# Two waits of TensorE in a fused attention and MLP kernel: later weight loads and reordered low-part products

### Which function is being tuned?

```python
scores = scale * np.matmul(q, k.transpose(0, 1, 3, 2))     # 16 heads, 768 x 768
scores = np.where(mask, scores, -1000000000.0)             # mask: equal hash buckets of q and k
attn = softmax(scores); x = attn @ v                       # (2, 8, 768, 64) -> (1536, 512)
...
h = np.maximum(x[mask] @ w1[e], 0.0)                       # 8 experts, 512 x 1024 and 1024 x 512
out[mask] = gate_w[mask, None] * (h @ w2[e])
...
h = x @ w_in                                               # 512 x 2048
g = np.maximum(h, 0.0) + np.log1p(np.exp(-np.abs(h)))
return (g @ w_out).astype(np.float32)                      # 2048 x 512
```

### What does the change do?

The two loads of expert 0's weights move from the passes i = 2, 3 to i = 6, 7 of the same loop, in the same place in the pass (after `load_v`). In `w_out_products`, for step 0 alone, the eight products of the high part of all four token tiles come first, then the wait for `sl`, then the four products with the low part. The products are the same.

```diff
@@ -391,7 +391,7 @@
                     load_raw(i, i % 2)
                 load_v(i, i % 2)
-                if i < 4:
+                if 5 < i < 8:
                     (load_w2, load_w1)[i % 2](0)
                 if i == H + 5:
@@ -1696,6 +1696,16 @@
                 pe.wait_ge(wo_split, k + 1)
                 pe.wait_ge(sh_ready, k + 1)
+                if type(k) is int and k == 0:
+                    for t in range(TPG):
+                        cols = slice(t * P, (t + 1) * P)
+                        T.matmul(acc[t], sh[u][:, cols], woh[u][:, :], start=True, stop=False)
+                        T.matmul(acc[t], sh[u][:, cols], wol[u][:, :], start=False, stop=False)
+                    pe.wait_ge(s_ready, k + 1)
+                    for t in range(TPG):
+                        last = T.matmul(acc[t], sl[u][:, t * P:(t + 1) * P], woh[u][:, :], start=False, stop=False)
+                    last.then_inc(step_done, 1)
+                    return
                 for t in range(TPG):
```

### What did one profiled run look like?

How to read it: one execution, slowest core, us unless ns; L and a number is a source line. 1 busy time by engine, 2 the same in 40 slices (tenths; PEclk the granted TensorE clock), 3 DMA queues, 4 the chain that set the end, 5 groups by cost and what they waited for, 6 DMA issues and landing times. The chain is left out here.

```text
span 729.6 us, 13094 instructions
## 1 busy us (share of the span) xinstructions
PE 710.0 (97%) x4028; PEld 603.3 (83%) x4028; DVE 558.3 (77%) x897; ACT 488.8 (67%) x919; POOL 329.8 (45%) x303
## 2 busy tenths in 40 slices
PE   7899999999999999999999999999999999999996
PEld 4799999999998788888888878788887888878884
DVE  8789999989998676449991262688878778887874
ACT  7768788878788656469982453566566566566562
POOL 7958778789751540000000000255545745557543
PEclk9989999999999999999999999999999999999999
DMA  4811111114153268149990000232232433234221
GB/s 140 298 36 41 59 48 39 59 36 148 40 187 142 74 215 314 75 159 347 341 363 0 0 29 0 58 101 101 86 104 92 151 101 100 87 90 170 86 79 65
DMA packets 40530, 85.05 MB, mean 117 GB/s; under 512 B 5584, under 2 KB 9840, under 8 KB 40496
## 3 DMA queue, kind: packets, MB, share of 16 engines
q1 hardware_dynamic: 37776, 77.01, 31.2%
q0 software_dynamic: 2000, 6.98, 3.0%
q10 hardware_dynamic: 720, 0.64, 0.3%
HBM read 76.82 MB, written 6.68 MB: 114 GB/s over the span
## 5 line engine op out<-in xcount | busy, mean ns | idle before, releaser
L606 POOL TENSOR_TENSOR hres<-hexp,hres 128x512 f32<-128x512 f32 x46 | 59.9, 1303 | 298.3 <-DVE hres L1338 201.6
L678 ACT ACTIVATE pTh<-psA 128x384 fp32r<-128x384 f32 x192 | 83.8, 490 | 42.2 <-PE psA L1416 41.0
L966 DVE TENSOR_TENSOR pTl<-psA,pTh 128x384 fp32r<-128x384 f32 x192 | 97.9, 551 | 11.6 <-ACT pTh L678 10.2
L1410 PE MATMUL psA<-K,Q 128*128 128x384 f32 x384 | 90.9, 359 | 6.2 <-DMA K<-bits 3.3
L959 DVE TENSOR_SCALAR_CACHE_REDUCE psA<-psA 128x768 f32<-128x768 f32 x96 | 91.8, 956 | 5.0 <-PE psA L1410 5.0
L662 ACT ACTIVATE probs<-psA,negmax 128x768 f32<-128x768 f32 x96 | 87.3, 910 | 0.3 <-DVE psA L959 0.3
L877 ACT ACTIVATE habs<-psA 128x512 f32<-128x512 f32 x48 | 28.7, 598 | 79.1 <-PE psA L1689 78.9
L1244 DVE TENSOR_TENSOR wil<-rawi,wih 128x512 fp32r<-128x512 f32 x48 | 77.5, 1617 | 0.0
L609 POOL TENSOR_TENSOR hsum<-hsum,hres 128x512 f32<-128x512 f32 x46 | 69.6, 1513 | 10.1 <-POOL hres L606 8.7
L1228 DVE SCALAR_TENSOR_TENSOR hTl<-psA,hTh 128x512 fp32r<-128x512 f32 x32 | 21.9, 687 | 67.5 <-ACT hTh L783 67.5
L1707 PE MATMUL psA<-woh,sl 128*128 128x512 f32 x184 | 71.8, 390 | 1.0 <-DVE sl L1317 1.0
(11 more groups left out here) (249 smaller groups left out, 1687.4 us busy)
## 6 DMA issues: line engine op xcount, KB each, us to landing
w2s<-in_moe_w SPq DMA_DIRECT2D x9, 2048.0 KB, 8.7
w1s<-in_moe_w SPq DMA_DIRECT2D x9, 2048.0 KB, 7.9
rawi<-in_moe_w_in SPq DMA_DIRECT2D x48, 256.0 KB, 2.6
rawo<-in_moe_w_out SPq DMA_DIRECT2D x48, 256.0 KB, 2.7
raw<-in_qk SPq DMA_DIRECT2D x16, 384.0 KB, 3.0
vs<-in_v SPq DMA_DIRECT2D x16, 192.0 KB, 2.4
x_rows<-X SPq DMA_DIRECT2D x1, 1728.0 KB, 6.5
x_rows<-X SPq DMA_DIRECT2D x1, 1512.0 KB, 5.5
```

The costliest lines, as they stand in the source:

```text
L678: nc.scalar.activation(pTh[u // TPGR % 2][:, g * TPH:(g + 1) * TPH, u % TPGR * P:(u % TPGR + 1) * P], psA[2][:, g, 0:HALF].rearrange("p (t ...
L966: V.tensor_tensor(pTl[u // TPGR % 2][:, g * TPH:(g + 1) * TPH, cols], psA[2][:, g, 0:HALF].rearrange("p (t n) -> p t n", t=TPH), pTh[u // ...
L1410: last = T.matmul(psA[u % 2][:, h, 0:HALF], qs[par][:, cols], ks[par][:, h * HALF:(h + 1) * HALF], start=start, stop=not start)
```

### What were the times without the change?

| what | value |
|---|---|
| time, median of 3 runs | 736.38 us (735.57 to 736.69) |
| profiled execution's own time | 731.37 us, span 729.6 us |
| PE busy | 710.0 us (97%) |
| DVE busy | 558.3 us (77%) |
| ACT busy | 488.8 us (67%) |
| POOL busy | 329.8 us (45%) |
| granted TensorE clock, 20 to 30 us, 30 to 40 us, 40 to 50 us | 1.00, 0.69, 0.97 |
| v of head 6 asked for (SP queue) | at 66.13 us |
| first scores of head 5 (PE) | at 78.28 us |
| first use of expert 0's w1 and w2 tiles | 245.4 us and 240.6 us (ACT) |

### Did it help?

New time over old: 0.9938, so faster.

| | before | after |
|---|---|---|
| median of 6 runs | 737.76 us (735.57 to 739.05) | 732.72 us (732.04 to 733.24) |
| profiled execution's own time | 731.37 us | 733.24 us |
| its span | 729.6 us | 731.4 us |

The kernel is 5.0 us faster; the ratio is 0.9938 with a 95% interval of 0.9919 to 0.9958. The two traces say the opposite: the span after is 1.8 us longer. That is a warning about the trace of before. Its execution took 731.37 us, while none of the kernel's six timed executions took less than 735.57 us, and none of the 44 timed beside the experiments less than 734.94 us. The trace of after is from an execution that lies among the timed ones.

What follows compares the result with a forecast made beforehand. TensorE, busy 97% of the span, was taken to bound the kernel. Gains of 5.8 us at head 2's rows and 0.4 us at step 0 sum to 6.2 us, giving 730.2 us, range 729.0 to 733.2 us.

Steps and rivals of the forecast that it cites:

- The main cause: Attention, head 2's first scores: K's hash-bit rows, queued behind w1's 2 MB load, leave TensorE idle 3.30 us.
- The term of 5.8 us: Attention, head 2: moving both loads removes the 3.30 us wait and 2.52 us of slow clock, 5.8 us together.
- the low-clock stretch: TensorE, 34.95 to 40.80 us: low granted clock makes instructions take 5.85 instead of 3.33 us; 2.52 us to gain.
- No new wait at the new place: Heads 5 and 6: rows behind the moved loads arrive in time, with some 2 us left before head 5.
- The 9.7 us: Queue ahead of head 5's rows: one load alone, issued near 66.5 us, should be through in about 9.7 us.
- Step 0 of the MLP: High products cover TensorE's 1.1 us wait, but VectorE's `sl` of step 1 lets only about 0.4 us survive.

Runs made afterwards that it cites:

- a copy of the kernel before: The kernel before with one more register operation per expert on each engine, which costs nothing; 737.03 us, ratio 0.9983 to the kernel before.
- a copy of the changed kernel: The changed kernel with one more register operation per expert on each engine; 732.42 us, ratio 0.9926 to the kernel before.

### Why was the prediction right, and what it missed?

The forecast was 730.2 us, 6.2 us below before, with a range of 729.0 to 733.2 us; measured were 732.72 us and 5.0 us, near the upper end of the range.

- **The main cause: the 2 MB load of w1 stood on the queue right in front of the hash-bit rows of head 2.** This was right. With the two loads moved alone the kernel took 732.67 us against 737.03 us for a copy of the kernel before, and with the load of w1 moved alone, and w2's left where it was, 732.68 us. TensorE's wait of 2.5 to 3.3 us for those rows, and the stretch at the lower clock behind it, are gone in both. The prediction held both loads to be the cause; moving w1's alone brings all of the gain. Whether w2's, still under way when w1's was issued, made the wait longer was not run: the rows landed 11.3 to 12.0 us after the issue of w1's load with w2's ahead of it, and 10.6 to 11.0 us after the issue of a load that stood alone.
- **The Trainium skill** (DMA: Bandwidth & Descriptors, Queues, rings and completion order) says that on each DMA engine the descriptors of a queue are consumed in ring order. The traces agree: the rows, asked for last at 26.31 to 29.29 us, landed at 34.71 us with the load issued at 22.69 us ahead of them, 1.1 us after that load had landed, and held up nothing when it was not ahead.
- **The term of 5.8 us was mis-sized.** It was the prediction's sum of the wait (3.30 us) and the low-clock stretch behind it (2.52 us), both from one execution. In two other executions with the old loads the same place cost 4.5 and 4.1 us: waits of 2.75 and 2.49 us, and a granted clock of 0.50 for 3.4 us in each, where the execution of before had it for 6.8 us (33.8 to 40.6 us). Moving the loads alone measured 4.4 us. So the path was right and its price too high: it was read off one execution, and the wait with the fall of the clock behind it differs from one to the next.
- **No new wait at the new place** was right, with less room than was said. The prediction let one load be through in 9.7 us and left some 2 us before head 5's scores. The 9.7 us was the time of a load itself, and the rows land behind it: they landed 10.9 us after the load's issue (60.66 to 71.58 us), 0.8 us ahead of the scores at 72.42 us. With the loads in passes 4 and 5, where 10.8 us lie between the load's issue and the need, head 3 waited 0.38 us and the kernel took 733.49 us.
- **Step 0 of the MLP**: the prediction said that of a 1.1 us wait only 0.4 us would survive, since VectorE's low part for step 1 comes no earlier. The mechanism was right: the wait in step 0 vanished and one of 0.79 us stood in step 1. What survived is 0.18 us in the traces; the whole change was 0.25 us faster than the loads alone, which is within the noise of those medians. The prediction compared the time when VectorE's low part was ready with the time of its use, 0.38 us later. It left out that TensorE started 0.06 us after VectorE was done and that the product behind the wait took 0.50 us against 0.39 us; 0.38 - 0.06 - 0.11 = 0.21 us is near what was measured. With the low products last in step 1 as well, the kernel took 731.50 us, 0.7 to 0.9 us less than a copy of the changed kernel.
- **What the prediction did not look at**: the profiled execution of before took 731.37 us while its timed ones took 735.57 us and more. It lacked a pause of some 7 us in the gathers behind attention, in which VectorE and ScalarE wait for a signal of TensorE. The traced executions of both kernels that lie among the timed ones have it: the same stretch of TensorE's work took 21.79 us in that trace, 28.58 us in a trace of a copy of the unchanged kernel, and 29.55 us in that of the changed one. This did not touch the forecast, because the change acts elsewhere, but it turned the comparison of the two traces round: a span 1.8 us longer for a kernel that is 5.0 us faster. What makes the pause, and whether it is there when no profile is recorded, is not shown.
- **The base** moved too: the median of before was 736.38 us of three runs when the forecast was made, and 737.76 us of six. Of the 2.5 us between 730.2 and 732.72 us, 1.4 are the base and 1.1 to 1.2 the size of the gain. Both went the same way, and the range was just wide enough for the two.

### What carries over to other kernels?

A queue's order is a schedule: put no large load in front of small transfers that an engine waits for soon, and judge it by the time from the load's issue to the need of what stands behind it. Here that was 9.0 us for head 2, which waited, and 11.8 us for head 5, which did not, with small transfers that landed 10.6 to 11.0 us after the issue of the 2 MB load ahead of them. A wait that one engine's program order fixes moves to the next step when the waiting engine is rearranged; cover both steps, or move the work of the engine that is late. Before reading a trace, hold the profiled execution's own time against the timed ones: where it lies outside them, something in it is not as usual, and spans of two traces can't be compared as a whole.

### What did the runs show of the hardware that was not expected?

- TensorE's semaphore updates can come 6.7 and 5.6 us behind the recorded start of their matmuls (0.26 us otherwise), 0.12 us apart, with 12 indirect gathers issued 1.25 us apart. With two in flight all came within 0.27 us; with three the common idle of VectorE was 5.1 us instead of 7.9 us, and the kernel took 727.39 us, 5.3 us less than the changed kernel, of which 0.7 to 0.9 us belong to the low products of step 1; with a limit of four it was as without. Updates are missing from the record in step with the lateness (of the gathers' 192, 61 were recorded in the trace after and 192 in that of before), so a part of the recording in it is not excluded.
- An idle of 2.49 us on TensorE was followed by 0.94 us at full clock and then by the lower level (granted clock 0.50 from 36 to 38 us), and idles of 2.75 and 3.30 us by groups at the lower level from the first one on (1.55 and 1.62 us). The clock was back at 38.3, 37.9 and 40.6 us.
- Two executions of the same kernel can differ by 3.6 us and more: 731.37 us for the one without the pause, 734.94 to 739.65 us for the 50 timed ones.
